# A fused attention, expert and FFN kernel: another place for one piece of weights at the border of the second FFN's halves, a low part in two pieces, and a copy in front of two activations at block borders

### What is the reference?

```python
def reference(**kwargs):
    attn_out = _attn_ref(q, k, v, w_phi)           # linear attention, 4 x 8 x 576 x 64, 128 features
    x = attn_out.transpose(0, 2, 1, 3).reshape(2304, 512)
    x = _moe_ref(x, ...)                           # top-1 of 8 experts, 512 -> 1024 -> 512
    return _moe2_ref(x, w_in, w_out)

def _moe2_ref(x, w_in, w_out):                     # w_in 512 x 2048, w_out 2048 x 512
    h = x @ w_in
    g = h * (1.0 / (1.0 + np.exp(-h)))             # silu
    return (g @ w_out).astype(np.float32)
```

### What was edited?

At the halves' border the weights of the last piece but one (job 10, the down piece f = 6) go to the first third of `ops` instead of the last, so they wait for M6 and not for M4; granules 1 and 2 move up by one third each. Job 10's high part stands earlier in ScalarE's list, its low part earlier in VectorE's, and granule 3's load stands in SyncE's list in front of the last two stores. The low part of granule 0 is made in two pieces, the second behind two additions of the last step; granule 2's high part stands behind the last two activations. At the two block borders ScalarE's copy of M1 of the next step stands in front of the activations C12 and C21, with the operands of M3 beside it, and VectorE's low parts are in another order.

```diff
--- before.py
+++ after.py
@@ -229,10 +229,10 @@
             return ops_flat[:, i * 28 * P:(i + 1) * 28 * P].rearrange("p (h n) -> p h n", h=2)
 
         def down_place(f):
-            return in_ops(2) if f == 6 else up_place(f)
+            return in_ops(0) if f == 6 else up_place(f)
 
         def granule_ops(g):
-            return (up_place(6), in_ops(0), in_ops(1))[g % 3]
+            return (up_place(6), in_ops(1), in_ops(2))[g % 3]
 
         raw4_flat = raw4[:].rearrange("p l c t -> p (l c t)")
         raw_a = raw4_flat[:, 0:16 * P].rearrange("p (l n) -> p l n", n=2 * P)
@@ -525,8 +525,10 @@
                     if f == 5:
                         load_y(b + 1, 1)
                 for c in (C11, C22, C12, C21):
+                    if n == STEPS - 1 and c == C12:
+                        load_granule(3)
                     store_h2(n, c)
-            for g in range(3, GRANULES):
+            for g in range(4, GRANULES):
                 load_granule(g)
 
             for i, st in enumerate(out_stored):
@@ -1266,7 +1268,10 @@
                 else:
                     f = m - (NF - U_EARLY)
                     to, src = down_place(f), w_raw[m % 2][:, T1:B11 + 1, :]
-                    act.wait_ge(m_done[M4], STEPS if f == 6 else STEPS - NF + f + 1)
+                    if f == 6:
+                        act.wait_ge(m_done[M6], STEPS)
+                    else:
+                        act.wait_ge(m_done[M4], STEPS - NF + f + 1)
                 nc.scalar.copy(to[:, 0, :], src.rearrange("p l n -> p (l n)")).then_inc(job_hi, 1)
 
             def granule_high(g):
@@ -1274,9 +1279,9 @@
                 if g == 0:
                     act.wait_ge(m_done[M4], STEPS - 1)
                 elif g == 1:
-                    act.wait_ge(m_done[M6], STEPS)
+                    act.wait_ge(m_done[M7], STEPS)
                 elif g == 2:
-                    act.wait_ge(m_done[M7], STEPS)
+                    act.wait_ge(m_done[M4], STEPS)
                 else:
                     act.wait_ge(granule_done, g - 2)
                 loaded, sums_ = granule_raw(g)
@@ -1293,10 +1298,11 @@
             for n in range(STEPS):
                 b, f = divmod(n, NF)
                 edge = f == NF - 1 and b + 1 < SB
-                copy_out(n, M1, copy1, ps_a, copied1, C11)
-                if f == 0:
-                    op_high(b, M3)
-                    op_high(b, M4)
+                if f or n == 0:
+                    copy_out(n, M1, copy1, ps_a, copied1, C11)
+                if n == 0:
+                    op_high(0, M3)
+                    op_high(0, M4)
                 if edge:
                     op_high(b + 1, M1)
                     op_high(b + 1, M5)
@@ -1304,10 +1310,12 @@
                     granule_high(0)
                 else:
                     copy_out(n, M5, copy5, ps_c, copied5, C22)
+                if f == 0 and n:
+                    op_high(b, M4)
                 copy_out(n, M6, copy2, ps_a, copied2, C12)
                 if n == STEPS - 1:
                     copy_out(n, M5, copy5, ps_c, copied5, C22)
-                    granule_high(1)
+                    job_high(JOBS - 2)
                 if n == 0:
                     store_tile(T_MAX - 1, 0)
                 if edge:
@@ -1324,15 +1332,17 @@
                 silu(n, C22, copy5, v22_done)
                 if edge:
                     op_high(b + 1, M7)
+                    op_high(b + 1, M3)
+                    copy_out(n + 1, M1, copy1, ps_a, copied1, C11)
                 if f in (4, 6) and b + 1 < SB:
                     move_raw(b + 1, 2 * f - 6)
                     move_raw(b + 1, 2 * f - 5)
                 if n == STEPS - 1:
-                    job_high(JOBS - 2)
-                    granule_high(2)
+                    granule_high(1)
                 silu(n, C12, copy2, v12_done)
                 silu(n, C21, bank[:, ps_a[n % 2], 0:HALF_T], m_done[M4])
 
+            granule_high(2)
             for g in range(GRANULES):
                 if g == 0:
                     job_high(JOBS - 1)
@@ -1654,17 +1664,23 @@
                 dve.wait_ge(done, count)
                 left_sums(loaded, made, granule_summed, 4 * g)
 
-            def granule_low(g):
+            def granule_low_piece(g, k):
                 loaded, made = granule_raw(g)
                 to = granule_ops(g)
-                parts = ((slice(0, 6 * P), loaded[:, A22:A12 + 1, :]), (slice(6 * P, 14 * P), made))
-                dve.wait_ge(granule_hi, 2 * (g + 1))
+                cols, src = ((slice(0, 6 * P), loaded[:, A22:A12 + 1, :]), (slice(6 * P, 14 * P), made))[k]
+                dve.wait_ge(granule_hi, 2 * g + 1 + k)
+                low = nc.vector.tensor_tensor(to[:, 1, cols], src.rearrange("p l n -> p (l n)"),
+                                              to[:, 0, cols].bitcast(F32), ALU.subtract)
+                if k == 1:
+                    low.then_inc(granule_lo, 1)
+
+            def granule_low(g):
+                to = granule_ops(g)
                 if g == 2:
-                    for k, (cols, src) in enumerate(parts):
-                        ins = nc.vector.tensor_tensor(to[:, 1, cols], src.rearrange("p l n -> p (l n)"),
-                                                      to[:, 0, cols].bitcast(F32), ALU.subtract)
-                    ins.then_inc(granule_lo, 1)
+                    granule_low_piece(g, 0)
+                    granule_low_piece(g, 1)
                 else:
+                    dve.wait_ge(granule_hi, 2 * (g + 1))
                     src = ((raw_a, raw_t)[g] if g < 2 else GRANULE_RING[(g - 3) % 4])[:, A22:S4 + 1, :]
                     nc.vector.tensor_tensor(to[:, 1, :], src.rearrange("p l n -> p (l n)"), to[:, 0, :].bitcast(F32),
                                             ALU.subtract).then_inc(granule_lo, 1)
@@ -1709,14 +1725,16 @@
                     op_low(b, M4)
                 if edge:
                     op_low(b + 1, M1)
+                    op_low(b + 1, M5)
                 add_out(n, M2, copy1, ps_b, copied1, v11_done)
                 add_out(n, M7, copy5, ps_a, copied5, v22_done)
                 if edge:
-                    op_low(b + 1, M5)
                     op_low(b + 1, M6)
+                    op_low(b + 1, M2)
+                if n == STEPS - 1:
+                    granule_low_piece(0, 1)
                 add_out(n, M3, copy2, ps_c, copied2, v12_done)
                 if edge:
-                    op_low(b + 1, M2)
                     op_low(b + 1, M7)
                 if f == 6 and b + 1 < SB:
                     for i in (M5, M7, M6, M4):
@@ -1732,9 +1750,9 @@
                 if 19 <= n < 22:
                     granule_sums(n - 19)
                 if n == STEPS - 2:
-                    granule_low(0)
+                    granule_low_piece(0, 0)
+            job_low(JOBS - 2)
             granule_low(1)
-            job_low(JOBS - 2)
             job_sums(JOBS - 1)
             for g in range(GRANULES):
                 if g + 2 < GRANULES:
```

### Where does the old version spend its time?

The page is one execution under the profiler, slowest core; times in us unless marked ns, Lnnn a source line. Parts: engine busy times, 40 slices in busy tenths (PEclk is TensorE's granted clock), DMA queues, the critical chain, the costliest instruction groups (busy, mean ns, idle before and its releaser), DMA issues.

```text
span 896.6 us, 19131 instructions
## 1 busy us (share of the span) xinstructions
PE 874.4 (98%) x6829; PEld 789.3 (88%) x6830; DVE 555.3 (62%) x823; ACT 433.7 (48%) x793; POOL 297.7 (33%) x264
## 2 busy tenths in 40 slices
PE   7999999979999999999999999999999999999997
PEld 5878888868888888888888899999999989999997
DVE  4767777768903699950280145642568798878882
ACT  4555555553344433344343566665666644343330
POOL 4677776643444445643453210000000011111111
PEclk9999999999999999999999999999999999999999
DMA  5455555414821677652120028645467545343421
GB/s 158 124 162 148 154 153 154 135 43 154 270 78 65 191 243 252 203 145 87 48 69 23 25 77 218 178 121 139 122 192 202 167 135 169 119 140 119 133 80 48
DMA packets 127445, 122.01 MB, mean 136 GB/s; under 512 B 35808, under 2 KB 102496, under 8 KB 127392
## 3 DMA queue, kind: packets, MB, share of 16 engines
q1 hardware_dynamic: 119680, 103.09, 39.4%
q0 software_dynamic: 3504, 11.28, 3.9%
q10 hardware_dynamic: 4208, 6.93, 2.1%
HBM read 86.39 MB, written 34.88 MB: 135 GB/s over the span
## 4 chain that ended last, share of the span: by engine, by line
PE 90%; SPq 4%; DVE 2%; DMA 1%; issue 1%; ACT 0%; POOLq 0%; POOL 0%; DVEq 0%; ACTq 0%
PE bank L712 23%; PE bank L714 23%; PE bank L713 23%; PE bank L786 4%; PE bank L726 3%; PE bank L740 3%; PE bank L923 2%; PE bank L707 2%; PE bank L767 2%; SPq L359 1%; PE bank L893 1%; PE bank L760 1%; PE bank L962 1%; SPq L361 1%; PE bank L868 1%
## 5 line engine op out<-in xcount | busy, mean ns | idle before, releaser
L695 POOL DMA_INDIRECT out<-temps,ids x18 | 25.1, 1396 | 326.2 <-DVE temps L1570 323.7
L712 PE MATMUL bank<-ops,place 128*128 128x384 f32 (+1 forms) x357 | 119.5, 335 | 2.3 <-DVE place L1669 2.1
L714 PE MATMUL bank<-ops,place 128*128 128x384 f32 (+1 forms) x357 | 118.3, 331 | 0.0
L713 PE MATMUL bank<-ops,place 128*128 128x384 f32 (+1 forms) x357 | 118.3, 331 | 0.0
L667 POOL TENSOR_TENSOR h_lo<-h_raw,h_hi 128x512 fp32r<-128x512 f32 x49 | 76.5, 1580 | 125.5 <-ACT h_hi L1176 125.5
L1632 DVE TENSOR_TENSOR temps<-temps,bank 128x384 f32<-128x384 f32 x72 | 39.8, 554 | 74.8 <-PE bank L714 74.5
L712 PE MATMUL bank<-place,ops 128*128 128x256 f32 x294 | 83.2, 283 | 0.0
L713 PE MATMUL bank<-place,ops 128*128 128x256 f32 x294 | 83.2, 283 | 0.0
L714 PE MATMUL bank<-place,ops 128*128 128x256 f32 x294 | 83.2, 283 | 0.0
L1541 DVE CAST w_hi<-ahead 128x1024 fp32r<-128x1024 f32 x48 | 53.4, 1113 | 45.8 <-PE bank L714 45.7
L712 PE MATMUL bank<-w_hi,h_hi 128*128 x200 | 80.4, 402 | 0.2 <-issue 0.2
(11 more groups left out here) (240 smaller groups left out, 2161.5 us busy)
## 6 DMA issues: line engine op xcount, KB each, us to landing
ahead<-in_moe_w SPq DMA_DIRECT2D x56, 512.0 KB, 4.4
h_rows<-temps SPq DMA_DIRECT2D x96, 192.0 KB, 2.4
w_raw<-h_rows SPq DMA_DIRECT2D x17, 512.0 KB, 4.1
y_sorted<-y ACTq DMA_DIRECT2D x25, 256.5 KB, 3.1
raw<-h_rows SPq DMA_DIRECT2D x10, 512.0 KB, 3.7
tail<-h_rows SPq DMA_DIRECT2D x9, 512.0 KB, 3.7
qk<-in_k SPq DMA_DIRECT2D x32, 128.0 KB, 2.8
vs<-in_v SPq DMA_DIRECT2D x32, 128.0 KB, 2.3
```

Source lines behind the costliest of these rows:

```text
L695: nc.gpsimd.indirect_dma_start(out=out[:, :], out_offset=bass.IndirectOffsetOnAxis(ap=ids[:, t:t + 1], axis=0), in_=o_sb[2 * (s % 2) + i], ...
L712: mm(o, left_hi, right_hi, start=first, stop=False, skip_group_check=shared)
L713: mm(o, left_hi, right_lo, start=False, stop=False, skip_group_check=shared)
L714: return mm(o, left_lo, right_hi, start=False, stop=last, skip_group_check=shared)
```

### How fast was the old version?

| | us |
|---|---|
| median of 3 runs | 896.69 (896.1 to 898.87) |
| the profiled execution | 898.41 |
| its span in the trace | 896.6 |
| PE busy | 874.4 (98%) |
| DVE busy | 555.3 (62%) |
| ACT busy | 433.7 (48%) |
| granted TensorE clock, mean | 0.996 |
| share of PE in the chain that ended last | 90% |

### What was predicted before the run?

TensorE was taken to bound the kernel where the change acts. Gains of 2.0 (granule 3's wait), 0.2 (hiccup) and 0.6 us (block borders) make 2.8, with restarts 2.9 us, so 893.8 us, range 892.8 to 895.6.

### Faster or slower?

New time over old: 0.9955, so close to no change.

The changed kernel takes 894.31 us (median of 10 runs, 893.89 to 896.79) against 898.01 us for the kernel before, run beside it (10 runs, 896.1 to 902.43). The ratio is 0.9955, with a 95% interval of 0.9941 to 0.9969: faster by 0.45%. The profiled execution took 894.23 us, with a span of 892.3 us.

The account below looks back on a forecast made before the run.

Parts of the forecast that it names:

- The sum: Whole kernel: 2.0 + 0.2 + 0.6 = 2.8 us, with restarts after each gap 2.9 us, so 893.8 us.
- TensorE bounds the kernel there, and nearly all of its waiting is the one at granule 3: Last 416 us: TensorE's waits come to 2.3 us, nearly all one 2.14 us wait for granule 3's low part.
- The load starts 2.6 us earlier, and 2.0 of 2.14 us of waiting go: Granule 3's load starts near 709.5 instead of 712.17; granule 3 is ready near 721.5, TensorE free at 722.0 before.
- The last low part follows the landing by the same 6.95 us as before: Granule 3: from its load's landing to its last low part still 6.95 us, so ready near 721.5.
- The load moves for 4.98 us: Granule 3's load in the kernel before: starts at 712.17, behind the last activation's store, and moves for 4.98 us.
- The eleventh piece's new place frees the load: Last step: the piece needs only M6, its low part runs about 708.8 instead of 710.7, freeing granule 3's load.
- Granule 0's low part in two pieces takes away a pause of 0.2 us: Last step: splitting it lets the additions in front run sooner and removes the 0.2 us hiccup at 705.56.
- With the copy in front the pauses at the block borders go, 0.6 us in all: Two block borders: TensorE's losses of about 0.25, then 0.1 us go once M1's copy precedes two activations; 0.6 us.
- The danger was a late granule 0 or 1, or stores that slow the load: Halves' border: a new 2 to 3 us wait replaces the old, time 896.7 or 897.5 us; slower given 0.04.

### Why was the prediction right?

The prediction was 893.8 us, in a range of 892.8 to 895.6; measured were 894.31 us and a ratio of 0.9955 (0.9941 to 0.9969). The main cause is the one forecast: TensorE no longer waits 2.14 us for the low part of granule 3 (the fourth piece of the second half's input), because that granule's load is issued 3.15 us earlier (2.31 us instead of 5.46 us after the first matmul of granule 0, where the second half begins). With the load held back to its old time and the places and other orders as changed, the wait came back (1.0 us), and granule 3 began 16.30 us after granule 0 instead of 15.11.

That the figures lie so near each other is in part luck. The sum forecast 2.9 us less than 896.69 us; measured were 3.7 us less, from 898.01 us, the median of the kernel before when it ran beside the changed one. The two errors, 0.8 and 1.3 us, offset each other for the most part.

- **TensorE bounds the kernel there, and nearly all of its waiting is the one at granule 3.** Right. Its busy time is unchanged (874.4 and 874.0 us), and the two halves of the second FFN took 3.44 us less: 2.30 between the starts of granule 0 and granule 3, 0.10 in the restart behind the wait, 1.04 in the first half.
- **The load starts 2.6 us earlier, and 2.0 of 2.14 us of waiting go.** Right in kind, a little short in size: all of it went, with 0.68 us to spare. The low part of the eleventh piece of weights, whose buffer the load fills, was forecast to end about 2.1 us after granule 0 begins and ended 2.21 us after it; the load started at once, 2.31 us after granule 0, where the prediction allowed 2.8.
- **The last low part follows the landing by the same 6.95 us as before.** This does not hold. In the changed kernel 8.3 us pass, because VectorE, which had waited 2.98 us for the load, no longer waits for it and comes to it at the end of its own list. So VectorE's list now sets when granule 3 is ready, and a still earlier load would give nothing. By the trace the load could take 5.2 us before VectorE waits and 5.9 us before TensorE does (an estimate: VectorE comes to it 7.53 us after granule 0, it is issued at 2.31, and 0.68 us are spare); the longest seen took 5.1.
- **The load moves for 4.98 us.** This was one reading of something that varies from 3.5 to 5.1 us. A second trace of the unchanged kernel had 4.0 us and waited 1.2 us, not 2.1. So the gain between granule 0 and granule 3 is 1.35 us against the one trace and 2.30 against the other, and the prediction took the one with the long load for the rule.
- **The eleventh piece's new place frees the load.** Not the whole truth. With the new places, putting the load behind the last two stores again changed nothing (15.10 against 15.11 us from granule 0 to granule 3). But with the old places, putting the load in front of the last two stores was all but enough when it took 4.1 us (15.16 us), because the last store, waiting for its activation, had held the load back by 1.35 us. With a load of 4.3 us and granule 4's of 6.6 us the order alone left a wait of 0.7 us. The new places let the load be issued another 1.80 us earlier (at 2.31 and not 4.11 us after granule 0), and that is the room for a long one.
- **Granule 0's low part in two pieces takes away a pause of 0.2 us.** Right; with the low part whole again the first half took 0.30 us longer, the pause of 0.2 us and 0.1 us at the matmul after it.
- **With the copy in front the pauses at the block borders go, 0.6 us in all.** The sum came out near, 0.71 to 0.76 us, but the copy alone would not have brought it, and the prediction did not see that: here it had luck. This is the step that failed. The copy of M1 put in front of the two activations alone made the first half 0.73 us slower, because ScalarE stands idle for 1.28 us until M1 is done while two activations wait behind the copy; the copy of M6, further down the list, comes late, and TensorE waits for it at M7 (0.56 us). In the changed kernel the cast of M3's operand (0.84 us) stands in that idle time and no longer between the activations and the copy of M6; the cast in front alone gave 0.31 us, and with it in place the copy was worth 0.61 us. What VectorE's new order adds was not tried alone.
- **The danger was a late granule 0 or 1, or stores that slow the load.** None of it came, but granule 0 was close: its low part ended 0.19 us before TensorE's first matmul on it (704.62 against 704.81), where the prediction had allowed 0.4. Granule 1's low part ended at 708.95, about 0.9 us before TensorE needed it (5.04 us after 704.81).

The sum of 2.9 us stands against 3.44 us in the traces and 3.7 us between the medians. The last 0.3 us cannot be told from noise: the first half begins anywhere from 523.55 to 527.08 us in the fourteen traces, behind code that no run changed.

### What carries over to other kernels?

Put a load in front of stores in one list where its buffer is free before their data are ready: here the last store had held it for 1.35 us. When an instruction is moved forward in an in-order list, look whether its input will be there; if not, the time it stands waiting has to be filled with something that is ready (a cast of 0.84 us here), or the move costs more than the pause it was to remove. Read a wait that ends on a transfer from more than one trace, and give the load a margin as large as its own spread. Then look for what is last now: here it is VectorE's list, and no longer the load.

### What did the runs show of the hardware?

The same load of 512 KB, issued at the same point of the work, took 4.0 to 5.1 us, and over all runs 3.5 to 5.1 us. What decides it was not tried.

A wait of about 2 us can be followed by a lower clock. Three traces had a wait of 2.1 or 2.2 us at granule 3. Two of them are compared here, both with 2.2 us. In one (the kernel before with the copy of M1 in front) the granted clock stayed at 1.00, as it did in the kernel before itself. In the other (with the cast of M3's operand in front) it fell right after. Its windows (us, busy of PE, PEld, DVE, ACT and POOL, granted clock, DMA share, GB/s):

```profile
720.00:725.00 5.00, 2.75 (x23) 2.55 (x22) 4.97 (x8) 2.78 (x4) 0.00 (x0) 1.00 0.37 107
725.00:730.00 5.00, 5.00 (x31) 5.00 (x30) 4.93 (x9) 2.16 (x3) 0.00 (x0) 0.66 0.50 143
730.00:735.00 5.00, 5.00 (x44) 5.00 (x43) 4.90 (x10) 1.78 (x2) 0.00 (x0) 1.00 0.51 172
```

The same window, 725 to 730 us, of the first:

```profile
725.00:730.00 5.00, 5.00 (x43) 5.00 (x43) 4.93 (x10) 2.16 (x3) 0.00 (x0) 1.00 0.52 135
```

With the clock at its lower level (1.2 GHz) for part of that window, matmuls started every 0.21 us and not every 0.12, and from the start of granule 3 to the last matmul the run took 168.07 us, where the other took 166.58: 1.49 us for the clock. The Trainium skill (TensorE: Matmul & The Clock Gate, "Part 1: The HAM clock gate") says that a gate sets the array's clock by how busy the array has lately been, and that its effect differs from run to run. That fits these traces: in none of the fourteen did the clock fall anywhere else in the two halves. With one fall in three traces, how often a wait of this length costs more than itself stays open; where the clock falls, taking the wait away is worth more than its length.
